# SyncE's load order in the attention stage: q and k first, then a pair's values and its w1 piece, which now wait for the pair in front

**Trace summary.** One profiled execution on the slowest core, in us unless ns is written; L12 is line 12 of the kernel. 1 busy time (PEld: TensorE's weight loads), 2 busy tenths in 40 slices (PEclk: granted clock), 3 DMA queues, 4 the chain that ended last, 5 costly groups with the idle time before them and its releaser, 6 DMA issues.

```text
span 697.1 us, 16104 instructions
## 1 busy us (share of the span) xinstructions
PE 674.5 (97%) x6029; PEld 611.0 (88%) x6030; DVE 397.1 (57%) x946; ACT 266.5 (38%) x596; POOL 165.9 (24%) x181
## 2 busy tenths in 40 slices
PE   6889999999999999999999999998989999999996
PEld 4678888899899899899899998887979999989894
DVE  6766776842157467377277398634718557265370
ACT  4445655542212113122122124335616655355341
POOL 3568867430000100100100302033030320312011
PEclk9999999999999999999999999999999999999999
DMA  7778876630310110200200531335546466375301
GB/s 267 204 206 240 240 227 189 168 102 0 123 46 1 30 16 0 45 0 0 45 0 0 164 147 20 149 83 180 176 152 224 156 226 235 113 250 182 132 31 39
DMA packets 45461, 83.82 MB, mean 120 GB/s; under 512 B 10858, under 2 KB 19052, under 8 KB 45296
## 3 DMA queue, kind: packets, MB, share of 16 engines
q1 hardware_dynamic: 40928, 72.26, 34.6%
q0 software_dynamic: 4496, 11.07, 5.0%
HBM read 73.83 MB, written 11.18 MB: 122 GB/s over the span
## 4 chain that ended last, share of the span: by engine, by line
PE 94%; DVE 2%; issue 1%; ACT 1%; DMA 1%; POOL 0%; SPq 0%; POOLq 0%; DVEq 0%
PE ps L822 29%; PE ps L941 16%; PE ps L933 16%; PE ps L864 14%; PE ps L704 6%; PE ps L767 3%; PE ps L729 2%; PE ps L750 2%; PE ps L779 2%; PE ps L719 2%; PE ps L746 1%; PE ps L923 1%; DVE w_s L1335 1%; PE ps L992 1%; DMA w_r<-in_w3t 1%
## 5 line engine op out<-in xcount | busy, mean ns | idle before, releaser
L822 PE MATMUL ps<-x_s,w_s 128*128 128x384 f32 x1152 | 201.8, 335 | 0.0
L822 PEld LDWEIGHTS ps<-x_s,w_s 128*128 128x128 f32 x1152 | 199.8, 188 | 0.6 <-issue 0.2
L941 PE MATMUL ps<-w_s,h_s 128*128 128x512 f32 x504 | 116.8, 391 | 0.9 <-DVE h_s L1335 0.9
L933 PE MATMUL ps<-x_s,w_s 128*128 128x256 f32 (+2 forms) x768 | 111.5, 306 | 3.7 <-issue 3.2
L933 PEld LDWEIGHTS ps<-x_s,w_s 128*128 128x128 f32 x768 | 109.8, 192 | 5.2 <-issue 4.0
L941 PEld LDWEIGHTS ps<-w_s,h_s 128*128 128x128 f32 x504 | 93.9, 188 | 20.3 <-DVE h_s L1335 1.1
L864 PE MATMUL ps<-w3o_s,h_s 128*128 128x512 f32 x432 | 101.0, 392 | 0.0
L864 PEld LDWEIGHTS ps<-w3o_s,h_s 128*128 128x128 f32 x432 | 80.4, 188 | 16.3
L1492 DVE CUSTOM_DVE_ANT_0 junk<-x_sb,wg 128x512 f32<-128x512 f32 x128 | 88.4, 690 | 4.1 <-DVE logits L1492 1.3
L1485 DVE TENSOR_TENSOR p_sb<-a_sb,ps 128x384 f32<-128x384 f32 x48 | 26.6, 555 | 110.5 <-ACT a_sb L1187 105.4
L1335 DVE TENSOR_TENSOR w_s<-e_raw,w_s 128x512 fp32r<-128x512 f32 (+1 forms) x96 | 81.1, 867 | 6.9 <-ACT w_s L1205 4.6
(11 more groups left out here) (149 smaller groups left out, 675.2 us busy)
## 6 DMA issues: line engine op xcount, KB each, us to landing
e_raw<-in_ew SPq DMA_DIRECT2D x16, 2048.0 KB, 8.5
qk_b<-in_qk SPq DMA_DIRECT2D x16, 582.0 KB, 5.8
v_b<-in_v SPq DMA_DIRECT2D x16, 288.0 KB
x_rows<-x_sb SPq DMA_DIRECT2D x18, 256.0 KB, 4.9
w_r<-in_w3t SPq DMA_DIRECT2D x16, 256.0 KB, 3.3
vw_b<-in_vwin SPq DMA_DIRECT2D x16, 240.0 KB, 3.9
vw_b<-in_vwin SPq DMA_DIRECT2D x16, 192.0 KB, 4.4
w_r<-in_wo SPq DMA_DIRECT2D x8, 256.0 KB, 6.9
```

The lines of the kernel that those rows point to most:

```text
L822: mm = nc.tensor.matmul(ps[:, 2 * (f % 2) + w, 0:C], w_s[:, s, col:col + P], x_s[:, r, k, :], start=(k == 0 and n == 0), stop=(k == KD - 1 ...
L933: mm = nc.tensor.matmul(ps[:, f % 2, 0:width], w_s[:, s, k * FF + f * P:k * FF + (f + 1) * P], x_s[:, r, k, c0:c0 + width], start=(k == 0 ...
L941: mm = nc.tensor.matmul(ps[:, 4 + m, :], h_s[:, s, f, P * m:P * (m + 1)], w_s[:, r, col:col + D], start=(f == 0 and n == 0), stop=(f == KF ...
```

**Timings so far.**

| what | value |
|---|---|
| measured, median of 3 (lowest to highest) | 695.38 us (694.63 to 697.06) |
| the profiled execution's own time, its span | 698.88 us, 697.1 us |
| busy over the span: PE, PEld, DVE, ACT, POOL | 97%, 88%, 57%, 38%, 24% |
| PE busy and granted clock, 36 to 44 us | 7.13 of 8.00 us, 0.79 |
| PE busy and granted clock, 84 to 92 us | 8.00 of 8.00 us, 1.00 |
| DMA share, 44 to 52 and 84 to 92 us | 0.80, 0.79 |

**Task.**

```python
# 4 batches, 8 heads, 576 tokens, head size 64
out_up    = repeat(softmax(q_d @ k_d.T * scale) @ v_d, 4)       # q_d, k_d, v_d: means of 4 tokens
out_local = softmax(where(abs(i - j) < 4, q @ k.T * scale, -1e9)) @ v
x = (out_up + out_local) as (2304 tokens, 512)
x = ((x @ w1) * (x @ w2) @ w3) @ w_out                          # all tokens
e = argmax(x @ w_gate); out = gate * (relu(x @ ew1[e]) @ ew2[e])  # one of 8 experts per token
```

**Change tried.** A counter `s_pvl` tells how many pairs have had their local values. `next_v(i)` waited for i - 1 of them, which is the last reader of the buffer, pair i-2. Now it waits for i, which is pair i-1, in all turns but the last two. Because SyncE works in order, the w1 piece behind it moves too. The load of q and k is taken one pair further ahead (pair i+3 instead of i+2) and stands between the w3 piece and the values. One load of q and k is issued ahead of the loop. Nothing is computed in another way.

```diff
-            def next_v(i, b):
-                sp.wait_ge(s_pvl, i - 1)
+            def next_v(i, b, done):
+                sp.wait_ge(s_pvl, done)
                 settled(sp)
                 load_vw(i, b)
                 sp.wait_ge(s_vm, i)
...
+            next_qk(4, 0)
             with sp.Fori(1, KD) as j:
                 for b in range(2):
                     i = 2 * j + b
-                    next_qk(i + 2, b)
                     next_half(i, b, j + 1)
-                    next_v(i, b)
+                    next_qk(i + 3, 1 - b)
+                    next_v(i, b, i)
                     sp.wait_ge(s_whi, i - 1)
                     settled(sp)
                     load_w1(j, b)
             for i in range(2 * KD, PAIRS):
-                if i + 2 < PAIRS:
-                    next_qk(i + 2, i % 2)
                 if i + 2 < NHALF:
                     next_half(i, i % 2, i // 2 + 1)
-                next_v(i, i % 2)
+                if i + 3 < PAIRS:
+                    next_qk(i + 3, (i + 3) % 2)
+                next_v(i, i % 2, i if i + 2 < PAIRS else i - 1)
```

**Effect.** New time over old: 1.0155, so slower.

The changed kernel takes 708.69 us (706.77 to 710.34, four executions), the kernel before 695.26 us beside it. The ratio is 1.0155, with an interval of 1.0115 to 1.0194. The profiled execution of the changed kernel took 707.36 us (span 705.6 us), 8.5 us over the span of before.

What follows compares the result with a forecast made beforehand. TensorE was taken to bound the stage, at about 7.6 us a pair. A likely gain of 0.5 us in the first pairs and a likeliest loss of 0.5 us about cancel, leaving 695.2 us, range 691.8 to 699.0 us.

Steps and rivals of the forecast that it cites:

- TensorE bounds the stage and nothing is added: Pairs: TensorE busy from 44 us at full clock, about 7.6 us a pair; the change adds and removes no work.
- A late pair gives the next one room, so about half counts: Pairs: lateness gives the next pair as much room; about half counts over 12 pairs, 0 to 3.6 us, likeliest 0.5.
- The means' values are the transfer at risk; the w1 piece behind them has room: SyncE's loads: the means' values may reach GpSimd late; the w1 piece and q and k have more room.
- They go out 1.1 us after the local values of the pair in front: Pair 8: local values end at 85.97 us, means' values go out 1.01 us after the windows, at about 87.1 us.
- They land 4.0 to 5.0 us after issue: Means' values, behind windows that take 4.2 us, with q and k ahead: 4.0 to 5.0 us, so 91.1 to 92.1.
- At most 0.6 us late, 3.6 us in all: GpSimd's result at TensorE, pair 8: on time or up to 0.6 us late; over 12 pairs 0 to 3.6 us.
- The prediction's middle: Pair 8's path to TensorE: GpSimd's result at 93.2 to 94.2 us, where TensorE wants it at 93.61 us.
- The wait costs only its own length: TensorE in the pairs: loss counted as lateness alone, 0 to 3.6 us; the clock appeared only in the possible gain.
- The stop in the first pairs may shrink by 0.5 us: Pair 1: TensorE's unexplained 2.07 us stop may shorten; likely gain 0.5 us, 2.7 us with the clock's part at best.
- The order counts only through the landing behind the new wait: SyncE's order: q and k ahead of the means' values counted only within their 4.0 to 5.0 us landing estimate.
- The strongest way to the other side: Means' values land 6 us after issue, GpSimd 1.5 us late every second pair or more, about 704 us; slower: 0.25.

**Why the prediction was wrong.**

The main cause of the slowdown, 1.6%, is that the values for the mean part of a pair reach GpSimd too late. TensorE waited for GpSimd's mean values six times, 6.7 us in all, and ran at a mean granted clock of 0.95 in place of 1.00 over these pairs. That is 6.5 us more idle and 4.9 us more busy time, together the 11.4 us that the pairs took longer. Three runs moved the issue of this transfer ahead and kept all or part of the change. With both new parts and the means' values merely swapped ahead of the windows the kernel took 699.08 us instead of 708.69 us; issued ahead of the new wait, 699.11 us; with the old wait and the means' values ahead of q and k, 699.4 us. In none of them did TensorE wait for the mean values from the third pair on. About two thirds of the loss went with these waits.

Point by point:

- **TensorE bounds the stage and nothing is added.** Right: 2,246 matmuls in both stretches, and 83.82 MB moved by both kernels. So all that the change could do was to make TensorE wait.
- **A late pair gives the next one room, so about half counts.** Right: the six waits lie one in every second pair.
- **The means' values are the transfer at risk; the w1 piece behind them has room.** Right: no wait for the w1 piece shows in the pairs.
- **They go out 1.1 us after the local values of the pair in front.** Right for pairs like the one it was read from, and short for the first ones. In the waiting pairs 9, 11 and 13 it took 0.99 to 1.02 us, in pairs 3, 5 and 7, whose loads are issued in SyncE's loop, 1.5 to 1.8 us; the mean of the six is 1.3. (The prediction's own figures give 85.97 + 1.01 = 86.98 us, where it wrote about 87.1.)
- **They land 4.0 to 5.0 us after issue.** This is the term that was mis-sized most. In the six waiting pairs they took 4.7 to 5.5 us, mean 5.1, where the middle of the estimate was 4.5. The trace had no landing time for this transfer; the 4.2 us of the windows was taken, which are issued ahead of it.
- **At most 0.6 us late, 3.6 us in all.** This is the step that failed. The mean of the six is 1.3 us to issue, 5.1 us to land, 2.1 us on GpSimd and 0.25 us from there to TensorE, 8.7 us in a pair of 7.6 us: 1.1 us late, and 6.7 us in all. The prediction's middle came out at 7.69 us against 7.64, a margin of nothing. Against it stood about 0.6 us of landing, 0.2 us of issue and a hop of 0.25 us that was left out.
- **The wait costs only its own length.** A term that was missing on the side of the loss. Behind three of the six waits TensorE went on at a lowered clock, behind the wait of 1.53 us at a mean of 0.71 for 5.9 us; in all this added 4.9 us of busy time to 6.5 us of idle time. The prediction named the clock, but only as something to win.
- **The stop in the first pairs may shrink by 0.5 us.** It didn't: 2.07 us before, 2.52 us in the changed kernel's trace. It was 1.50 us with the new wait alone, 0.65 us in the first trace of the new order alone, and absent with the means' values ahead of the new wait. Its cause stays open, as no run was aimed at it. The Trainium skill ("DMA: Bandwidth & Descriptors", "Queues, rings and completion order") says that a DMA engine alternates between the queues that have work, by packets; how instruction fetches fare against the loads is not shown by any run here.
- **The order counts only through the landing behind the new wait.** The prediction priced q and k in front of the values as part of the landing time, and not what they do with the old wait. The new wait alone made it 702.38 us, ratio 1.0082. The new order alone, q and k ahead of the values with the old wait, made it 703.46 and 703.74 us on two chips, ratios 1.0115 and 1.0070. In the order alone the means' values took 5.5 to 7.8 us to land, behind q, k and the windows. The Trainium skill ("DMA: Bandwidth & Descriptors", "Queues, rings and completion order") says that each DMA engine takes the descriptors of one queue in the order of the ring; this case agrees: swapping two issues in SyncE's order was enough to move the waits from the mean values to the windows.

The strongest way to the other side that the prediction named, GpSimd 1.5 us late in every second pair and 704 us, had the right consumer and the right rhythm. Its sizes were not what happened: the landing took 5.1 us and not 6, and TensorE was 1.1 us late. The time still went above its 704 us. The clock's 4.9 us, for which it had no term, is a part of that.

What stays open is the last half per cent. With the means' values in time, all three kernels stayed at 1.0044 to 1.0056 of the kernel before. The windows are then late by up to 0.95 us in three to five pairs (1.9 to 2.4 us in total), which fits most of the 3 to 4 us, but no kernel had both transfers early with the rest of the change kept. Nor do the runs say exactly how the timed 13.4 us divides, since the profiled executions lie only 8.5 us apart: the one of before was 3.6 us above its median, the one of the changed kernel 1.3 us below.

**What to carry to other kernels.**

When a load is made to wait for a later event, add up the whole path from that event to the consumer: the hop to the issuing engine, all issues in front, the landing under this queue's backlog, the helper engine's work and the hop back. Compare it with the period; if the margin is under the scatter of the landing, here about 1 us, expect waits. In one in-order queue put first what has the longest chain behind it (here the means' values, with 2 us of GpSimd work), and put bulky loads that are needed a pair later last, as the kernel before had it. Price a wait of a busy TensorE at more than its length: here the clock fell behind three of six waits, and cost about 1.7 us each time.

**What the runs showed of the hardware that was not expected.**

- A wait of 1.53 us in an otherwise full TensorE was followed by 5.91 us at a mean granted clock of 0.71; a wait of 1.24 us by 5.87 us at 0.71; but behind waits of 0.96 and 1.22 us the clock stayed at 1.00. From 139 to 146.1 us, around a wait of 0.98 us, it was 0.76. So the length of a wait alone doesn't tell what follows. In all seven traces after the changes, from the third pair on, the clock fell behind 8 of the 12 waits of 0.92 to 1.53 us, a wait for the windows among them, and behind none of the 22 waits of 0.16 to 0.83 us. Inside such a stretch there are whole windows at 0.50, the lower of the two levels, 1.2 GHz. The Trainium skill ("TensorE: Matmul & The Clock Gate", "Part 1: The HAM clock gate") says that only the half and the full level exist and that the choice follows TensorE's recent activity; by that, 0.71 is a mean over both levels, and the trace agrees.

```profile
88.70:89.93 1.23, 0.00 (x1) 0.03 (x1) 1.13 (x5) 1.00 (x6) 1.15 (x3) 1.00 0.94 319
89.93:95.80 5.87, 5.87 (x28) 4.73 (x29) 2.21 (x7) 2.40 (x7) 3.93 (x4) 0.71 0.54 145
...
91.00:92.00 1.00, 1.00 (x7) 0.91 (x6) 0.67 (x2) 0.28 (x1) 0.53 (x1) 0.50 1.03 257
...
107.80:113.80 6.00, 5.93 (x109) 4.93 (x111) 3.21 (x9) 3.31 (x10) 4.27 (x5) 1.00 0.53 149
```

- One transfer of 288 KB, issued by the same instruction, landed after 4.3 to 5.5 us where SyncE spread its issues over the pair, and after 5.5 to 7.8 us where it came last in a burst behind q, k and the windows. The kernel with the order alone, whose margin lies in that scatter, had waits of 2.5 us in one execution and 5.4 us in another.
